# Leaving out the missing older keys in the second sequence's first attention tile, in programs written out per block

**Trace summary.** One profiled execution on the slowest core, in us unless ns is written; L12 is line 12 of the kernel. 1 busy time (PEld: TensorE's weight loads), 2 busy tenths in 40 slices (PEclk: granted clock), 3 DMA queues, 4 the chain that ended last, 5 costly groups with the idle time before them and its releaser, 6 DMA issues.

```text
span 622.3 us, 9076 instructions
## 1 busy us (share of the span) xinstructions
PE 603.6 (97%) x3048; PEld 489.2 (79%) x3048; DVE 423.4 (68%) x657; ACT 309.9 (50%) x661; POOL 291.7 (47%) x244
## 2 busy tenths in 40 slices
PE   4889999999999999999999999999999999999996
PEld 3667877878877877788888888888888888888884
DVE  5946566553655655365554499888869888599885
ACT  5753443432434434221111288667588666687662
POOL 3566377200000000004444588886568776487672
PEclk9899999999999999999999999999999999999999
DMA  6663333310112001022233300000010000100001
GB/s 213 223 209 111 121 119 114 111 41 18 41 25 80 17 17 34 0 68 68 102 101 103 101 1 1 1 1 1 2 67 0 0 0 0 67 1 1 2 0 71
DMA packets 24980, 35.05 MB, mean 56 GB/s; under 512 B 1904, under 2 KB 16496, under 8 KB 24944
## 3 DMA queue, kind: packets, MB, share of 16 engines
q1 hardware_dynamic: 24656, 34.34, 17.0%
q10 hardware_dynamic: 288, 0.26, 0.1%
HBM read 31.45 MB, written 3.15 MB: 56 GB/s over the span
## 4 chain that ended last, share of the span: by engine, by line
PE 94%; DMA 2%; POOL 1%; ACT 1%; issue 1%; SPq 1%; DVE 1%; POOLq 0%; DVEq 0%; ACTq 0%
PE ps_h L625 31%; PE ps_y L658 21%; PE ps_y L660 20%; PE ps_o L625 5%; PE ps_s L625 5%; PE ps_o L596 3%; PE ps_w L570 3%; PE ps_o L583 2%; DMA keys<-in_qk 2%; PE ps_y L514 1%; PE ps_h L529 1%; PE ps_h L556 1%; PE ps_s L543 0%; PE ps_o L543 0%; SPq L415 0%
## 5 line engine op out<-in xcount | busy, mean ns | idle before, releaser
L625 PE MATMUL ps_h<-xy_hi,win_hi 128*128 (+1 forms) x280 | 111.8, 399 | 0.0
L625 PE MATMUL ps_h<-xy_hi,win_lo 128*128 (+1 forms) x280 | 109.2, 390 | 0.0
L625 PE MATMUL ps_h<-xy_lo,win_hi 128*128 (+1 forms) x280 | 109.1, 390 | 0.0
L1283 POOL TENSOR_TENSOR win_lo<-stage,win_hi 128x1024 fp32r<-128x1024 f32 x8 | 19.2, 2396 | 185.8 <-DVE win_hi L1071 185.8
L1095 DVE RECIPROCAL ps_h<-denom 128x512 f32<-128x512 f32 x24 | 80.6, 3360 | 17.2 <-POOL denom L1290 16.7
L1290 POOL TENSOR_TENSOR denom<-denom,q_abs 128x512 f32<-128x512 f32 x48 | 62.5, 1303 | 62.7 <-ACT denom L825 62.7
L805 ACT ACTIVATE g_hi<-g 128x512 fp32r<-128x512 f32 x48 | 30.2, 630 | 100.2 <-PE ps_y L658 62.0
L658 PE MATMUL ps_y<-g_hi,wout_hi 128*128 128x512 f32 x192 | 77.4, 403 | 0.3 <-ACT g_hi L805 0.3
L1079 DVE TENSOR_SCALAR g<-ps_h,alpha_sb 128x512 f32<-128x512 f32 x48 | 36.0, 750 | 58.8 <-PE ps_h L625 55.4
L658 PE MATMUL ps_y<-g_hi,wout_lo 128*128 128x512 f32 x192 | 74.9, 390 | 0.0
L660 PE MATMUL ps_y<-wout_hi,g_hi 128*128 128x512 f32 x192 | 74.8, 390 | 0.0
(11 more groups left out here) (140 smaller groups left out, 1175.9 us busy)
## 6 DMA issues: line engine op xcount, KB each, us to landing
keys<-in_qk SPq DMA_DIRECT2D x22, 360.0 KB, 5.2
vv<-in_vt SPq DMA_DIRECT2D x22, 256.0 KB, 3.2
stage<-in_w_in SPq DMA_DIRECT2D x8, 512.0 KB, 3.5
stage<-in_w_out SPq DMA_DIRECT2D x8, 512.0 KB, 3.7
out<-xy_raw SPq DMA_DIRECT2D x11, 256.0 KB, 2.2
xy_raw<-in_w_in SPq DMA_DIRECT2D x4, 512.0 KB, 6.6
xy_raw<-in_w_out SPq DMA_DIRECT2D x4, 512.0 KB, 5.1
xy_raw_lo<-in_w_in SPq DMA_DIRECT2D x4, 512.0 KB, 5.4
```

What stands on the lines that cost most here:

```text
L625: mm = pe.matmul(place, w[:, kc, cut], x[:, blk, kc, :], start=(kc == 0 and n == 0), stop=(kc == KC - 1 and n == 2))
L1283: pool.tensor_tensor(lo, raw, rounded, ALU.subtract).then_inc(w_ready, 1)
```

**Timings so far.**

| | value |
|---|---|
| time, median of 3 runs | 623.55 us (620.83 to 623.71) |
| the profiled execution's own time | 624.06 us |
| its span | 622.3 us |
| mean granted TensorE clock | 0.995 |
| PE busy | 603.6 us, 97% |
| DVE busy | 423.4 us, 68% |
| ACT busy | 309.9 us, 50% |
| POOL busy | 291.7 us, 47% |
| PE's share of the chain that ended last | 94% |

**Computes.**

```python
scores = scale * np.matmul(q, k.transpose(0, 1, 3, 2))          # q, k, v: 2 x 8 x 768 x 64
rel = pos[:, None] - pos[None, :]
is_global = pos[None, :] < n_global                               # 8
is_local = (rel >= 0) & (rel < n_local)                           # 96
dist = np.where(is_global & ~is_local, n_local, np.abs(rel))
scores = scores - slopes[:, None, None] * dist
scores = np.where(is_global | is_local, scores, -1e9)
a = softmax(scores)
x = np.matmul(a, v)                                               # then 1536 x 512
h = x @ w_in1;  x = (max(h, 0) + alpha * min(h, 0)) @ w_out1
h = x @ w_in2;  g = (a0 + a1 h + a2 h^2 + a3 h^3) / (1 + |b0| |h| + |b1| h^2 + 1e-6)
out = g @ w_out2
```

**Patch.** For tile 6 the score matmuls take 128 of the 232 key columns, the transposes and the matmuls with the values only the own half (`j = 1`), and VectorE's and ScalarE's operations of that tile the same part. Since the choice now hangs on the block's number, the two hardware loops over the passes are written out in Python, so PE's and ACT's programs hold both passes; PE's second pass has no waits for weights (`wait_w` is `blk == 0`). VectorE's program was already written out. The loads stay whole.

```diff
--- before.py
+++ after.py
@@ -195,6 +195,14 @@
         def sides(d):
 
             return (1,) if d < 2 else (0, 1)
+
+        def used_sides(ab, d):
+
+            return (1,) if (BT * ab + d // 2) % TPB == 0 else (0, 1)
+
+        def used_keys(ab, d, at=0):
+
+            return slice(at + (OLD if used_sides(ab, d) == (1,) else 0), at + KEYS)
 
         side_rows = OLD, P
         side_cols = slice(0, OLD), slice(OLD, KEYS)
@@ -567,7 +575,8 @@
 
                         part = slice(DH * h, DH * h + DH)
                         mine = keys[part, d // 2 % 2, pair + p]
-                        mm = pe.matmul(ps_w[:, h, KEYS * p:KEYS * (p + 1)], mine[:, KEYS:QK], mine[:, 0:KEYS], start=True, stop=True)
+                        mm = pe.matmul(ps_w[:, h, used_keys(ab, d, KEYS * p)], mine[:, KEYS:QK], mine[:, used_keys(ab, d)],
+                                       start=True, stop=True)
                 mm.then_inc(scored, 2)
 
             def turn_prob(ab, i):
@@ -578,7 +587,7 @@
                 else:
                     pe.wait_ge(probT_ready, s)
                 for h in range(2):
-                    for j in range(2):
+                    for j in used_sides(ab, i // 2):
                         rows, cols = (P, slice(0, P)) if j == 0 and i == 0 else (side_rows[j], side_cols[j])
                         mm = pe.transpose(ps_o[0:rows, (2 * h + j) * P:(2 * h + j + 1) * P],
                                           prob[:, i // 2 % 2, p, h, cols], ident[:, :])
@@ -590,11 +599,12 @@
                 pe.wait_ge(v_in[pair // 2], (s - pair) * 4 + 16)
                 for p in range(2):
                     for h in range(2):
-                        for j in range(2):
+                        for j in used_sides(ab, d):
                             cols = slice((2 * (pair + p) + h) * DH, (2 * (pair + p) + h + 1) * DH)
                             rows = slice(0, side_rows[j])
                             mm = pe.matmul(ps_o[DH * h:DH * h + DH, p * P:(p + 1) * P], vv[rows, j, cols],
-                                           probT[rows, p, (2 * h + j) * P:(2 * h + j + 1) * P], start=(j == 0), stop=(j == 1))
+                                           probT[rows, p, (2 * h + j) * P:(2 * h + j + 1) * P],
+                                           start=(j == used_sides(ab, d)[0]), stop=(j == 1))
                 mm.then_inc(attended, 2)
 
             def hidden(layer, blk, m, half, order, wait_w, place, alone):
@@ -686,8 +696,8 @@
             first_attend(DOUBLES - 1)
             for m, kc in ((0, 0), (0, 1), (1, 0), (0, 2), (0, 3), (1, 1), (1, 2), (1, 3)):
                 first_hidden(m, kc)
-            with pe.Fori(0, BLOCKS - 1) as blk:
-                run_block(0, blk, True, "block", True, False)
+            for blk in range(BLOCKS - 1):
+                run_block(0, blk, True, "block", blk == 0, False)
             run_block(0, BLOCKS - 1, False, "layer", False, True)
             with pe.Fori(0, BLOCKS - 1) as blk:
                 run_block(1, blk, False, "block", True, False)
@@ -780,7 +790,7 @@
                 for h in range(2):
                     act.wait_ge(biased, s * 2 + (2 * h + 2))
                     for p in range(2):
-                        part = ps_w[:, h, KEYS * p:KEYS * (p + 1)]
+                        part = ps_w[:, h, used_keys(ab, d, KEYS * p)]
                         act.activation(part, part, ACT.Exp, bias=negmax[:, 0, p, h:h + 1], scale=-1.0,
                                        accum_out=rowsum[:, 0, p, h, 0:1]).then_inc(exped, 1)
 
@@ -788,7 +798,10 @@
                 s, p = STEPS * ab + i, i % 2
                 act.wait_ge(prob_turned, s + 1)
                 act.wait_ge(attended, s - p)
-                act.activation(probT[:, p, :], ps_o[:, :], ACT.Copy).then_inc(probT_ready, 1)
+                cut = slice(used_sides(ab, i // 2)[0], 2)
+                act.activation(probT[:, p, :].rearrange("p (h j t) -> p h j t", h=2, j=2)[:, :, cut, :],
+                               ps_o[:, :].rearrange("p (h j t) -> p h j t", h=2, j=2)[:, :, cut, :],
+                               ACT.Copy).then_inc(probT_ready, 1)
 
             def attend(ab, d):
                 s, pair = double(ab, d)
@@ -871,7 +884,7 @@
                 return blk + (m - 1) // MC, (m - 1) % MC
 
             split1(0, 0)
-            with act.Fori(0, BLOCKS - 1) as blk:
+            for blk in range(BLOCKS - 1):
                 for what, arg in block_events(0, True, "block"):
                     if what == "split":
                         split1(blk + arg // MC, arg % MC)
@@ -1035,8 +1048,8 @@
                 for h in range(2):
                     for p in range(2):
 
-                        part = ps_w[:, h, KEYS * p:KEYS * (p + 1)]
-                        dve.tensor_tensor_reduce(out=part, in0=dist[:, at:at + KEYS], in1=part,
+                        part = ps_w[:, h, used_keys(ab, d, KEYS * p)]
+                        dve.tensor_tensor_reduce(out=part, in0=dist[:, used_keys(ab, d, at)], in1=part,
                                                  scale=slope(2 * (pair + p) + h), scalar=LEAST, op0=ALU.add, op1=ALU.min,
                                                  accum_out=negmax[:, 0, p, h:h + 1]).then_inc(biased, 1)
 
@@ -1048,9 +1061,11 @@
                 dve.reciprocal(rden[:, :, :], den[:, :, :]).then_inc(rden_ready, 2)
                 dve.wait_ge(rden_ready, s + 2)
                 dve.wait_ge(prob_turned, s - 2)
+                cut = used_keys(ab, d)
                 for h in range(2):
-                    dve.tensor_tensor(prob[:, d % 2, :, h, :], ps_w[:, h, 0:2 * KEYS].rearrange("p (a j) -> p a j", a=2),
-                                      rden[:, :, h].unsqueeze(2).to_broadcast([P, 2, KEYS]), ALU.mult).then_inc(prob_ready, 2)
+                    dve.tensor_tensor(prob[:, d % 2, :, h, cut], ps_w[:, h, 0:2 * KEYS].rearrange("p (a j) -> p a j", a=2)[:, :, cut],
+                                      rden[:, :, h].unsqueeze(2).to_broadcast([P, 2, cut.stop - cut.start]),
+                                      ALU.mult).then_inc(prob_ready, 2)
 
             def attend(ab, d):
                 s, pair = double(ab, d)
```

**Effect.** The kernel needs nearly the same time, 0.41% less.

The changed kernel takes 619.55 us (median of 6 runs, 617.76 to 620.68), the kernel before 622.47 us beside it (median of 6 runs, 620.83 to 623.71). The ratio is 0.9959 with a 95% interval of 0.9940 to 0.9979: 0.4% less, by the ratio some 2.6 us (the medians differ by 2.92), and clear of no change. A later set of runs gave 0.9962 (0.9945 to 0.9978).

The account below looks back on a forecast made before the run. The prediction took TensorE alone to bound the first layer's stage (99% of the chain); values 1.0, transposes 0.9 and scores 0.7 us, summed as 2.5 us, gave a forecast of 621.0 us, range 618.8 to 623.6 us.

Parts of the forecast that it names:

- the larger chance, 0.69: Whole kernel: time within 0.5% of before; faster by over 0.5% had 0.24, slower by over 0.5% had 0.07.
- Only what leaves PE's queue counts: First layer's stage, about 45 to 300 us: PE alone sets the pace; shorter VectorE and ScalarE work brings next to nothing.
- The terms of the sum: PE's share for tile 6, two doubles: values 1.0 us, transposes 0.9 us, scores 0.7 us, put together as 2.5 us.
- Value matmuls: Tile 6's value groups on PE: 8 records in 0.66 us instead of 16 in 1.15, 0.49 us less each double, 1.0 us.
- Transposes: Tile 6's transposes on PE: two fewer in each of four groups, about 0.11 us from start to start, 0.9 us.
- Scores: Tile 6's score matmuls on PE: 128 of 232 columns, 0.10 us a record, some 0.35 us less each double, 0.7 us.
- Writing out the loops brings nothing of its own: Turn of the pass, 160.17 us: layer matmuls follow without a gap, so the branch is already hidden; no gain.
- The rival: Written-out second pass: PE or ScalarE starve for instructions, gaps sum to some 6 us, ending about 627 us; no separate chance given.
- Everything behind the tile is bound by TensorE: Behind tile 6 everything is PE-bound, so the 2.5 us should reach the kernel's end.

**Why the prediction was right.**

The change saves 2.4 to 2.6 us of 622, 0.4%, and it does so because TensorE streams fewer columns and fewer matmuls for one tile (2.53 us less in the tile's own groups) in a stage where nothing but TensorE sets the pace. The forecast was 621.0 us and 0.4% less than before, from a sum of 2.5 us, with the larger chance, 0.69, on a move within 0.5%; the measured ratio is 0.9959. (The median of 619.55 us is below 621.0 because the kernel before, too, ran at 622.47 us in the longer set and not at 623.55.)

Only what leaves PE's queue counts. This held in both directions. With the cut on TensorE alone the kernel took 620.03 us, ratio 0.9955, the whole gain; with the cut on VectorE and ScalarE alone it took 621.53 us, ratio 0.9992, none of it, though those engines were busy for 2.4 and 1.5 us less around the tile.

The terms of the sum. Value matmuls were put at 0.49 us less for each double, from the first tile's narrow groups: 0.49 us in the trace. Transposes at 0.22 us for each of four groups: 0.22 us. Scores at 0.35 us for each double, from 0.10 us a record scaled by the columns (128 of 232): 0.35 us. Scaling the group's whole 0.99 us in that way would have given 0.44 us; the part of a group that doesn't go by its columns had to be left out, and was. The terms add to 2.56 us and were put down as 2.5; the groups themselves got 2.53 us shorter, the pass over the tile 2.39 us. The remaining 0.14 us are in the layer's matmuls, which took 91.39 us in the pass instead of 91.25; the forecast took them as unchanged, and why they slow down isn't shown. With the cut made in seven tiles and part by part, the scores bring 0.34 us a double, the transposes 0.22 us a group and the values 0.49 us a double in their own groups.

The Trainium skill, "TensorE: Matmul & The Clock Gate", section "Back-to-back issue gap", gives the isolated gap of a matmul of N columns at full clock as N/2.4 + 2.5 ns. By that page's figures 128 columns take 43 ns less than 232, an estimate of 0.35 us for eight. The trace agrees in the sum: 0.99 us became 0.64 us. Record by record it looks different: within a group the records start two at a time, about 7 ns apart, and from one such pair to the next it was 196 ns with 232 columns and 112 ns with 128, so a pair got 84 ns shorter.

Writing out the loops brings nothing of its own. With the loops written out and nothing cut the kernel took 621.75 us, ratio 0.9995, and a pass 113.41 us against 113.42; with the loops kept and a tile of each pass cut (which leaves out a part of the second tile's attention), the first pass took 2.41 us less, and from there to the end it took 2.17 us less. The rival, that the longer programs starve the engines for instructions, fell too: the instruction queue moved 0.38 MB instead of 0.29, and TensorE showed no gap for it at the turn.

Everything behind the tile is bound by TensorE, so the saving reaches the end. From the second pass's first score group to the end the two profiles differ by 0.04 us (458.12 and 458.16). Cutting seven tiles brought 16.6 us, 2.37 us a tile, without a single wait of TensorE from 45 to 300 us, so the stage has room for several times this gain.

One thing the forecast had not seen: the two profiles differ by 4.7 us, twice the change's worth. The other half, 2.35 us, lies in the lead-in that the change doesn't touch. Of it 1.67 us were there at the seventh score group (24.62 against 22.95 us), ahead of any difference in the clock; the granted clock of TensorE fell from 1.00 to 0.50 behind it in one profile and not in the other, and at most the remaining 0.68 us go with that.

**What to carry to other kernels.**

Where one engine's queue is full, a cut is worth what it takes out of that queue, read from start to start of the groups and not from busy time or mean durations; a narrower group of the same kind elsewhere in the trace gives the price before anything is built. To compare two profiles when a change is small, measure between landmarks on both sides of it, here the first score group of each pass: the passes agreed within 0.05 us from run to run, where whole spans scattered by several us. And when work is cut for one iteration of a loop, writing the loop out can be taken as free where the limiting engine runs through the turn without a gap, but test it on its own.

**What the runs showed of the hardware.**

The lead-in's scatter goes with the clock. In twelve profiles without spare matmuls, TensorE was idle ahead of its seventh score group for 1.90 to 2.48 us in five, and in all five the granted clock then fell to 0.5, the lower level of 1.2 GHz, between 24 and 30 us; the first pass began at 49.1 to 50.8 us. In the other seven the idle time was 1.28 to 1.74 us, the clock stayed at 1.00 and the pass began at 46.8 to 48.5 us. About half of the difference, 1.0 us on average, was there before the clock fell. With spare matmuls in those gaps no run of 24 had a mean granted clock below 0.997 (of 34 runs of the kernel before 13 had 0.996 or less), and the changed kernel's times lay within 1.5 us instead of 3.9. The Trainium skill, "TensorE: Matmul & The Clock Gate", section "HAM oscillation — how this bites in real kernels", warns that idle gaps make the clock fall back to half; the profiles agree in kind, with gaps shorter than those of its example.

TensorE also begins at the lower level. PE's timeline of the kernel before:

```profile
13.37 1.92 PE L514 MATMUL ps_y<-keys 64*128 64x232 f32 x8
...
16.48 1.05 PE L514 MATMUL ps_y<-keys 64*128 64x232 f32 x8
```

The same group takes 1.92 us and then 1.05 us, nearly the step seen where the granted clock reads 0.50 (1.99 us for a value group instead of 1.15). The windows read 1.00 from the start, but the trace's record of the clock begins only at 15.4 us there, between the two groups, and a window without a record reads as 1.00. In the profile of the changed kernel it begins at 13.5 us, and the group that starts at 11.89 us takes 1.82 us. So it is the durations that tell the clock of the first microseconds.

Spare matmuls aren't free there: 13 float32 matmuls of 128 by 128 (26 records) took 5.92 us at the very start, about 0.23 us a record, where such records took about 0.12 us later (16 in 1.95 us), and they held the first scores up by 2.8 us. They do bring the full level earlier: with them the clock's record begins at 8.2 us, and the first scores behind them took 1.16 us instead of 2.08. The kernel as a whole gained nothing by it (620.56 us against 619.41).
